# Four output tiles contracted together instead of three, and buffers cleared in halves by two engines

### What does this kernel compute?

```python
# attention: B, H, S, D = 4, 8, 768, 64; chunks of 32 tokens, context 16 left, 8 right, 8 memory slots
scores = scale * np.matmul(q_c, k_full.transpose(0, 1, 3, 2))
a = softmax(scores)                       # max, exp, sum + 1e-9
out[:, :, c_start:c_end] = np.matmul(a, v_full)
...                                       # real part of fft over tokens and channels, norm, MLP 512-2048-512
# gated convolution: x is (4, 768, 512), d_ff = 1024, 3 taps
h = np.maximum(x @ w_in, 0.0)
for k in range(3):
    conv_out += conv_w[k][None, None, :] * hp[:, k:k + S, :]
gate = 1.0 / (1.0 + np.exp(-conv_out))
return (h * gate @ w_out).astype(np.float32)
```

### What was edited?

The convolution contracts tiles 0 to 3 side by side, in banks 0, 1, 4 and 2 (bank 2 is also one of the expansion's), and tiles 4 and 5 alone. The turns of tiles 4 and 5 move into the middle of the contraction of those tiles, and ScalarE's order of copies changes. At the start, VectorE clears the even halves of keys and then values, GpSimd the odd halves; the load of the identity is issued by ScalarE's queue instead of SyncE's.

```diff
-    k_zeroed, v_zeroed = sem("k_zeroed"), sem("v_zeroed")
+    zeroed = [sem("zeroed_even"), sem("zeroed_odd")]
...
-    def zero(api, tile, zeroed):
-        for i in range(NB):
-            api.memset(tile[:, i], 0.0).then_inc(zeroed, 1)
+    def zero(api, u):
+        for tile in (k_win, v_win):
+            for i in range(NB):
+                api.memset(tile[:, i, u], 0.0).then_inc(zeroed[u], 1)
...
         def _(sp):
-            sp.dma_start(ident_sb[:], core.ident_dram).then_inc(core.ld_id, 16)
...
                 sp.dma_start(q_sb[:, n % NB], q[b, t]).then_inc(ld_qk[n % NB], 16)
-                if n < NB:
-                    sp.wait_ge(k_zeroed, n + 1)
                 for u in range(2):
+                    if n < NB:
+                        sp.wait_ge(zeroed[u], n + 1)
                     sp.dma_start(k_win[u::2, n % NB, u], k[b, t, u::2]).then_inc(ld_qk[n % NB], 16)
...
-                if n < NB:
-                    sp.wait_ge(v_zeroed, n + 1)
                 for u in range(2):
+                    if n < NB:
+                        sp.wait_ge(zeroed[u], NB + n + 1)
                     sp.dma_start(v_win[u::2, n % NB, u], v[b, t, u::2]).then_inc(ld_v[n % NB], 16)
...
-            zero(nc.gpsimd, v_win, v_zeroed)
-            pool.wait_ge(v_zeroed, NB)
+            zero(nc.gpsimd, 1)
+            pool.wait_ge(zeroed[1], 2 * NB)
...
         def _(act):
+            act.dma_start(ident_sb[:], core.ident_dram).then_inc(core.ld_id, 16)
...
-            zero(nc.vector, k_win, k_zeroed)
+            zero(nc.vector, 0)
...
-    BH, BT, BACC = (2, 6), 5, (0, 1, 4)
+    BH, BT = (2, 6), 5
+    BACC, TOGETHER = (0, 1, 4, 2, 0, 1), 4
...
-            nc.scalar.activation(o_sb[:, t % 3, :], ps[:, BACC[t % 3], :], ACT.Copy).then_inc(o_kept, 1)
+            nc.scalar.activation(o_sb[:, t % 3, :], ps[:, BACC[t], :], ACT.Copy).then_inc(o_kept, 1)
...
-                last = nc.tensor.matmul(ps[:, BACC[t % 3], :], g[:, m, cols], w,
+                last = nc.tensor.matmul(ps[:, BACC[t], :], g[:, m, cols], w,
...
-                for s in range(4):
-                    if not last:
+                for word in "upper0 upper1 upper2 keep0 keep1 upper3 keep2 keep3 upper4 keep4 upper5 keep5".split():
+                    step, s = word[:-1], int(word[-1])
+                    if step == "keep":
+                        keep_out(b, s)
+                    elif not last:
                         upper(b + 1, s)
-                for t in range(TILES):
-                    keep_out(b, t)
-                    if not last and t in (2, 3):
-                        upper(b + 1, t + 2)
...
             def batch(b, first=False, last=False):
+                if not first:
+                    pe.wait_ge(o_kept, b * TILES - 2)
                 for m in range(M2T):
                     expand(b, m)
                 if not first:
                     pe.wait_ge(o_kept, b * TILES)
+                pe.wait_ge(relu_done, b * M2T + M2T - 1)
                 for m in range(M2T):
                     pe.wait_ge(g_lo_ready, b * M2T + m + 1)
-                    for t in range(3):
+                    for t in range(TOGETHER):
                         done = contract(t, m)
                         if m == M2T - 1:
                             done.then_inc(o_done, 1)
                     if not last and m >= M2T - 4:
                         turn(b + 1, m - M2T + 4)
-                for t in range(3, TILES):
-                    pe.wait_ge(o_kept, b * TILES + t - 2)
+                for t in range(TOGETHER, TILES):
+                    pe.wait_ge(o_kept, b * TILES + t - TOGETHER + 1)
                     for m in range(M2T):
                         done = contract(t, m)
+                        if not last and m == 3:
+                            turn(b + 1, t)
                     done.then_inc(o_done, 1)
-                    if not last and t < TILES - 1:
-                        turn(b + 1, t + 1)
```

### What does the profiler show before the change?

The page is one execution under the profiler, slowest core; times in us unless marked ns, Lnnn a source line. Parts: engine busy times, 40 slices in busy tenths (PEclk is TensorE's granted clock), DMA queues, the critical chain, the costliest instruction groups (busy, mean ns, idle before and its releaser), DMA issues.

```text
span 1021.4 us, 15403 instructions
## 1 busy us (share of the span) xinstructions
PE 981.0 (96%) x6360; PEld 882.4 (86%) x6360; DVE 433.0 (42%) x667; ACT 295.3 (29%) x535; POOL 174.8 (17%) x164
## 2 busy tenths in 40 slices
PE   4899998999999999999999999999999999999998
PEld 3788787899999999999999999999898897997996
DVE  5455545454232222322322223225277195293490
ACT  2455645532111111111111111114144143253341
POOL 5766662000000000000000000000024033042041
PEclk9999998999999999999999999999999999999999
DMA  8979937540200202002002020052020300201001
GB/s 310 410 225 332 336 147 242 171 141 28 93 1 23 71 1 93 1 1 92 0 13 79 0 92 2 1 155 91 34 72 1 123 2 31 92 0 41 21 1 62
DMA packets 41401, 92.73 MB, mean 91 GB/s; under 512 B 6912, under 2 KB 7040, under 8 KB 41088
## 3 DMA queue, kind: packets, MB, share of 16 engines
q1 hardware_dynamic: 37312, 82.08, 23.2%
q10 hardware_dynamic: 3456, 6.29, 1.6%
q0 software_dynamic: 576, 3.55, 0.9%
HBM read 66.74 MB, written 25.17 MB: 90 GB/s over the span
## 4 chain that ended last, share of the span: by engine, by line
PE 66%; issue 19%; POOL 8%; DMA 3%; SPq 2%; DVE 1%; ACT 1%; POOLq 0%; ACTq 0%
PE ps L806 26%; PE ps L821 26%; PE ps L541 7%; POOL g_lo L1235 6%; DMA k_win<-in_k 3%; PE ps L1179 2%; PE ps L505 2%; PE ps L532 1%; PE ps L795 1%; PE ps L515 1%; SPq L249 1%; SPq L259 1%; PE ps L597 1%; POOL sums L305 0%; DMA y_scratch<-u_sb 0%
## 5 line engine op out<-in xcount | busy, mean ns | idle before, releaser
L806 PE MATMUL ps<-un_hi,w 128*128 128x384 f32 x1024 | 285.8, 339 | 1.6 <-ACT mix_sb L400 1.6
L821 PE MATMUL ps<-w,h_hi 128*128 128x512 f32 x768 | 241.0, 395 | 0.0
L806 PEld LDWEIGHTS ps<-un_hi,w 128*128 128x128 f32 x1024 | 187.2, 188 | 6.1 <-ACT mix_sb L400 1.8
L782 DVE SCALAR_TENSOR_TENSOR h_lo<-ps,h_hi 128x384 fp32r<-128x384 f32 x128 | 71.2, 556 | 280.0 <-ACT h_hi L721 280.0
L806 PE MATMUL ps<-un_lo,w 128*128 128x384 f32 x512 | 171.8, 336 | 0.0
L721 ACT ACTIVATE h_hi<-ps 128x384 fp32r<-128x384 f32 x128 | 62.8, 491 | 375.7 <-PE ps L806 375.7
L821 PEld LDWEIGHTS ps<-w,h_hi 128*128 128x128 f32 x768 | 144.0, 188 | 27.5
L821 PE MATMUL ps<-w,h_lo 128*128 128x512 f32 x384 | 149.4, 389 | 0.9 <-DVE h_lo L782 0.9
L1169 PE MATMUL ps<-y_hi,v 128*128 128x384 f32 x512 | 130.7, 334 | 0.8 <-issue 0.8
L1179 PE MATMUL ps<-v,g_hi 128*128 128x512 f32 x384 | 118.8, 390 | 0.0
L1235 POOL TENSOR_TENSOR g_lo<-conv,g_hi 128x768 fp32r<-128x768 f32 x32 | 68.7, 2154 | 192.9 <-ACT g_hi L1103 192.9
(11 more groups left out here) (89 smaller groups left out, 1033.3 us busy)
## 6 DMA issues: line engine op xcount, KB each, us to landing
v_win<-in_v SPq DMA_DIRECT2D x48, 260.0 KB, 5.7
k_win<-in_k SPq DMA_DIRECT2D x48, 256.0 KB, 5.7
w_raw<-in_moe_w SPq DMA_DIRECT2D x16, 512.0 KB, 3.6
q_sb<-in_q SPq DMA_DIRECT2D x24, 256.0 KB, 5.5
mix_scratch<-mix_sb ACTq DMA_DIRECT2D x24, 256.0 KB, 6.2
u_sb<-x_scratch SPq DMA_DIRECT2D x8, 768.0 KB, 4.6
mix_in<-mix_scratch SPq DMA_DIRECT2D x8, 768.0 KB, 6.3
y_scratch<-u_sb SPq DMA_DIRECT2D x8, 768.0 KB, 3.6
```

The source lines that it names most:

```text
L782: nc.vector.scalar_tensor_tensor(out=h_lo[:, m % 2, :], in0=ps[:, BH + m % 2, 0:HALF], scalar=0.0, in1=h_hi[:, m % 2, :].bitcast(F32), op0 ...
L806: last = nc.tensor.matmul(ps[:, BH + m % 2, 0:HALF], w[:, cols], x[:, par, c, :], start=(k == 0), stop=(k == 3 * ND - 1))
L821: last = nc.tensor.matmul(ps[:, BACC[s], :], h[:, m % 2, cols], w, start=(m == 0 and j == 0), stop=(m == M1T - 1 and j == 2))
```

### How long did it take before?

| | before |
|---|---|
| median of the runs | 1024.45 us |
| profiled execution, its own time | 1023.41 us |
| its span | 1021.4 us |
| TensorE (PE) busy | 981.0 us, 96% |
| VectorE (DVE) busy | 433.0 us, 42% |
| ScalarE (ACT) busy | 295.3 us, 29% |
| GpSimd (POOL) busy | 174.8 us, 17% |
| DMA | 92.73 MB, mean 91 GB/s |

### What was expected?

The prediction took TensorE to set the pace in the convolution, with few waits. Its terms, 3.5 + 1.3 + 0.6 us of waits there and 0.6 us at the start, sum to 6.0 us, so 1018.4 us, range 1015.5 to 1021.8.

### Faster or slower?

Run time went down by 0.75%.

The changed kernel took 1018.11 us (median of 11 runs, 1013.36 to 1020.60), beside 1024.73 us (median of 11, 1022.66 to 1029.58) for the kernel before. The ratio is 0.9925, with a 95% interval of 0.9906 to 0.9944: 7.7 us less, between 5.7 and 9.6 us.

What follows compares the result with a forecast made beforehand.

Steps and rivals of the forecast that it cites:

- The wait for o_sb: Convolution: TensorE idles 1.18 us before tile 3 in three batches, as ScalarE copies turn 3 first; 3.5 us would go.
- nine matmuls in between: Convolution: nine matmuls of about 0.23 us, said to be tile 3's, lie between tile 0's copy and tile 4.
- The waits for y_lo and g_lo: Convolution: four tiles per channel group take a third longer, so TensorE's waits of 1.3 and 0.6 us both go.
- 5.4 us of idle time: Convolution: TensorE's waits for o_sb, y_lo and g_lo together, 3.5, 1.3 and 0.6 us, all expected to go.
- Turn 5: Convolution: placed 12 matmuls (2.7 us) before the next batch, it should fit, since turn 3 took 1.95 us.
- The start: Kernel start: keys ready about 0.85 us sooner, query load 0.45 us; part may be lost to other loads, 0.6 us counted.
- The other side: Start and convolution: bunched loads delay later scores, turn 5 and tile 3's copy stall batches; about 1026 us, slower 0.02.
- The forecast 6.0 us: Whole kernel: the total gain, 3.5 + 1.3 + 0.6 us in the convolution and 0.6 us at the start.

### Why was the prediction right?

The main cause: TensorE paces the convolution, and its stage there fell from 283.1 to 276.0 us because its seven waits went (three for o_sb, three for y_lo, one for g_lo). The changed convolution alone, with the old start, took 1017.98 us, a ratio of 0.9930 (0.9903 to 0.9957), where the whole change has 0.9925 (0.9906 to 0.9944).

- **The wait for o_sb (forecast 3.5 us): right in its cause, too small in size.** ScalarE works in order, and it had the copy of turn 3 ahead of that of output tile 0. So the bank that TensorE needed next stayed taken, though tile 0's last matmul had ended at about 859.8 us and its copy started at 862.14 us. With three tiles together as before and only these copies reordered, the stage is 278.9 us: 4.2 us of the 7.1 us come from the order alone. With four tiles together and the old order it is 280.3 us: the wait is back in full. The forecast named the order, but also told of the fourth bank and of nine matmuls in between (those of tiles 1 to 3, and not of tile 3 as it says) as if the fourth tile did part of it. It doesn't: with three tiles together, the six matmuls of tiles 1 and 2 and the turn already cover the copy.
- **The waits for y_lo and g_lo (1.3 + 0.6 us): right, and again larger.** The forecast had it that four tiles per channel group take a third longer, so that ScalarE, VectorE and GpSimd keep up. With the fourth tile the waits are gone, and that is worth the remaining 278.9 - 276.0 = 2.9 us. A fifth tile adds nothing (276.0 us).
- **Why 5.4 us of idle time were worth 7.1 us.** The profile counts idle from the modelled end of the last matmul. But TensorE overlaps its matmuls: one of 512 columns is recorded with 0.39 us, and the next starts 0.23 us after it. Before the wait for o_sb the idle is 1.18 us; from the turn's start to the next matmul's start it was 1.77 us, where it is 0.35 us without the wait. The difference, 1.42 us, is the cost, and putting three such waits back cost 4.3 us, 1.43 us each. For the other two kinds, in the timeline of the kernel before:

```profile
854.87 0.61 PE L1179 MATMUL ps<-v,g_hi 128*128 128x512 f32 x2
855.93 0.66 PE L1152 MATMUL ps<-ident_sb,y_in 128*128 128x128 f32 x4 [0.44 <-DVE y_lo L1122]
856.35 0.47 PE L1179 MATMUL ps<-v,g_lo 128*128 128x512 f32 x1
...
996.29 0.61 PE L1179 MATMUL ps<-v,g_hi 128*128 128x512 f32 x2
997.54 0.50 PE L1179 MATMUL ps<-v,g_lo 128*128 128x512 f32 x1 [0.63 <-POOL g_lo L1235]
997.87 0.62 PE L1179 MATMUL ps<-v,g_hi 128*128 128x512 f32 x2
```

  For y_lo, the last matmul before the wait starts at about 855.10 us and the turn at 855.93 us, 0.83 us where 0.23 us is usual: 0.60 us for an idle of 0.44 us. The next matmul then starts 0.42 us after the turn, where 0.35 us is usual, 0.07 us more. For g_lo it is 1.02 us where 0.23 us is usual, and then 0.33 us where 0.23 us is: 0.9 us for an idle of 0.63 us. Three times 1.42, three times 0.66 and once 0.9 us make 7.1 us, what the stage lost. All of this could be read in the trace before the change; what was mis-sized is the term of the waits, the sum of idle times taken as the sum of costs. The Trainium skill, "TensorE: Matmul & The Clock Gate", sections "Single matmul latency" and "Back-to-back issue gap", gives a bf16 matmul of 512 columns a latency of (398 + 512)/2.4 = 379 ns and an isolated gap of 512/2.4 + 2.5 = 216 ns. The trace agrees nearly, with 389 ns and 227 ns for these fp32r matmuls. The same section gives about 131 ns per matmul of 512 columns for a sustained stream with weight loads between the matmuls. These matmuls are such a stream, and their 227 ns do not bear it out.
- **Turn 5, moved to twelve matmuls before the next batch: right.** It was forecast to need 1.95 us of 2.7 us. No wait stands there after the change. Moved to three matmuls before the next batch it costs 0.95 us a batch, and the stage goes to 278.9 us.
- **The start (forecast 0.6 us): neither confirmed nor refuted.** The start's change alone gave 0.9993 (0.9977 to 1.0009): 0.7 us less, from 2.4 us less to 0.9 us more. The first scores do start 0.75 us earlier and the fifth tile's 1.7 us earlier, but 15 us on the lead is 0.2 us. The first stretch, up to the MLP, is unsteady, and its length follows the granted clock. In six traces with the old start the mean granted clock of the first 185 us was 0.97 (179.9 and 181.8 us), 0.96 (183.2 and 183.8 us) and 0.95 (184.1 us twice); from 185 to 1005 us it was 1.00 in every trace. At the lower level a tile's scores took 1.94 us, at 2.4 GHz 1.08 us. The whole new start had 0.95 with 182.3 us and 0.94 with 184.9 us, the clearing in halves without the move of the identity 0.98 with 178.0 us and 0.95 with 181.5 us, and the move alone 0.96 with 186.8 us, the one trace that is far off this line. So at the same clock of 0.95 the clearing in halves was 1.8 and 2.6 us shorter than the old start, and in the trace after, a lower clock took this back. That is too few traces to call it shown, and why the clock fell further there is not known.
- **The other side (about 1026 us, by bunched loads at the start and a stall at turn 5): did not happen.** Values cleared after keys were still ready when SyncE came to them: their first load was issued at 5.21 us, in the kernel before at 6.33 us. And TensorE has no wait at the end of a batch.

The forecast 6.0 us and the measured 7.7 us (5.7 to 9.6) differ mainly by the 1.7 us that the idle times leave out, as far as an interval of 4 us can tell. That the median, 1018.11 us, lies within 0.3 us of the forecast 1018.4 us is luck: the executions scatter from 1013.36 to 1020.60 us.

What stays open is what sets the first 45 us. Leaving 1.73 MB of table loads out gave 3.1 us (1.5 to 4.6), so they have a part, by themselves or through the clock, which was higher without them (0.9952 beside 0.9924); moving 1.15 MB of them from 28 us to 47 us gave nothing (0.9920 beside 0.9925), so those bytes, in the later part of the stretch, had none that can be measured.

### What carries over to other kernels?

A wait on the pacing engine is priced from start to start, less the usual spacing of the same pair, and not by the idle time in brackets: here each wait cost 0.2 to 0.3 us more than that, together a quarter of the sum. Where an in-order engine serves two streams, look for a copy that frees a bank standing behind one that cannot start yet; reordering two words gave 4.2 us here, and an extra bank gave nothing for that wait. Before a start-up is tuned, compare the spread of the start-up stretch among executions (about 4 us here) with the microsecond to be won, and set the granted clock beside each length.

### What was not expected of the hardware?

The DMA engines carried 411 to 412 GB/s on the mean for the 28 us from 16 to 44 us, before and after, with one core running. The Trainium skill, "DMA: Bandwidth & Descriptors", section "Where 436 GB/s comes from", puts the ports' ceiling at 435 GB/s, and the trace stays under it. The same section says that for transfers between HBM and SBUF a limit of about 358 GB/s binds instead. These were nearly all such loads (queries, keys, values and tables), and their 412 GB/s do not agree with that.

The length of the stage that TensorE paces is the same to 0.1 us from trace to trace (276.05, 276.0, 276.0, 276.0 us), while the stretch fed by transfers varied by 4 us at the same code. Nearly all of the scatter of the timed runs (8.6 us among 29 runs of the kernel before) can lie there, and it goes with the granted clock: the fastest of the 29 (1022.53 us) has a mean of 0.995 over the execution, the slowest (1031.11 us) 0.987.

VectorE clears 1024 elements per partition in 0.91 us and 2048 in 1.76 us, but the idle time between two such clearings shrank as well, from 0.38 us to 0.16 us, when each was half as long. That wasn't followed up.
